# Gated slots ordered by token half in a fused attention and two-MLP kernel

**Trace summary.** One profiled execution on the slowest core, in us unless ns is written; L12 is line 12 of the kernel. 1 busy time (PEld: TensorE's weight loads), 2 busy tenths in 40 slices (PEclk: granted clock), 3 DMA queues, 4 the chain that ended last, 5 costly groups with the idle time before them and its releaser, 6 DMA issues.

```text
span 1402.8 us, 21723 instructions
## 1 busy us (share of the span) xinstructions
PE 1302.1 (93%) x8582; PEld 1090.2 (78%) x8582; DVE 985.6 (70%) x1364; ACT 444.2 (32%) x700; POOL 142.8 (10%) x132
## 2 busy tenths in 40 slices
PE   9988788888888896979889899999999999999999
PEld 7767677767677786958778788988888888888887
DVE  5687877768687873775858575586676677668666
ACT  5444344444445431424334343120111121012100
POOL 0103112121312010000000010110010020010000
PEclk9999999999999998989999999999999999999999
DMA  9697575666656479446061518964335545444401
GB/s 356 230 365 255 179 245 180 222 211 235 197 181 202 154 258 376 158 189 207 35 238 46 195 46 312 375 212 165 121 110 192 180 149 180 150 131 158 162 0 61
DMA packets 142421, 267.27 MB, mean 191 GB/s; under 512 B 11376, under 2 KB 49776, under 8 KB 140016
## 3 DMA queue, kind: packets, MB, share of 16 engines
q1 hardware_dynamic: 142320, 265.88, 54.7%
HBM read 186.12 MB, written 79.71 MB: 190 GB/s over the span
## 4 chain that ended last, share of the span: by engine, by line
PE 73%; DVE 11%; DMA 8%; issue 4%; ACT 2%; POOL 1%; SPq 1%; DVEq 0%; POOLq 0%; ACTq 0%
PE psum L1065 8%; PE psum L1067 8%; PE psum L1066 8%; PE psum L1006 6%; PE psum L1007 6%; PE psum L1008 6%; PE psum L1102 4%; PE psum L1103 4%; PE psum L1104 4%; PE psum L960 4%; PE psum L962 3%; PE psum L961 3%; DMA quarter<-h_scratch 2%; PE psum L909 2%; DVE g_s L1683 2%
## 5 line engine op out<-in xcount | busy, mean ns | idle before, releaser
L960 PE MATMUL psum<-a_hi,m_hi 128*128 128x288 f32 x768 | 240.4, 313 | 42.8 <-DVE a_lo L1530 19.8
L961 PE MATMUL psum<-a_lo,m_hi 128*128 128x288 f32 x768 | 229.9, 299 | 0.0
L962 PE MATMUL psum<-a_hi,m_lo 128*128 128x288 f32 x768 | 229.2, 298 | 0.0
L960 PEld LDWEIGHTS psum<-a_hi,m_hi 128*128 128x128 f32 x768 | 147.3, 192 | 88.0 <-DVE g_s L1683 29.3
L1006 PE MATMUL psum<-ring_hi,ow_hi 128*128 128x512 f32 (+1 forms) x420 | 159.0, 379 | 22.1 <-DVE ring_lo L1581 22.1
L1581 DVE TENSOR_TENSOR ring_lo<-quarter,ring_hi 128x1024 fp32r<-128x1024 f32 (+1 forms) x105 | 118.4, 1128 | 57.9 <-ACT ring_hi L1272 57.6
L1007 PE MATMUL psum<-ring_lo,ow_hi 128*128 128x512 f32 (+1 forms) x420 | 158.0, 376 | 0.0
L1008 PE MATMUL psum<-ring_hi,ow_lo 128*128 128x512 f32 (+1 forms) x420 | 157.7, 376 | 0.0
L1683 DVE SCALAR_TENSOR_TENSOR g_s<-g_s,psum 128x288 f32<-128x288 f32 x192 | 85.3, 444 | 102.1 <-ACT g_s L1356 102.0
L1272 ACT CAST ring_hi<-quarter 128x1024 fp32r<-128x1024 f32 (+1 forms) x105 | 101.5, 967 | 168.1 <-PE psum L1008 166.9
L961 PEld LDWEIGHTS psum<-a_lo,m_hi 128*128 128x128 f32 x768 | 147.7, 192 | 0.0
(11 more groups left out here) (202 smaller groups left out, 2534.8 us busy)
## 6 DMA issues: line engine op xcount, KB each, us to landing
h_scratch<-h_out SPq DMA_DIRECT2D x96, 288.0 KB, 4.1
quarter<-h_scratch SPq DMA_DIRECT2D x16, 1536.0 KB, 7.3
wa_hi<-w_scratch SPq DMA_DIRECT2D x70, 256.0 KB, 4.9
wa_lo<-w_scratch SPq DMA_DIRECT2D x70, 256.0 KB, 5.3
wb_hi<-w_scratch SPq DMA_DIRECT2D x70, 256.0 KB, 2.8
wb_lo<-w_scratch SPq DMA_DIRECT2D x70, 256.0 KB, 3.1
kT<-in_kT SPq DMA_DIRECT2D x8, 1152.0 KB, 7.3
v_sb<-in_v SPq DMA_DIRECT2D x8, 1152.0 KB, 8.8
```

What stands on the lines that cost most here:

```text
L960: nc.tensor.matmul(in_ps(n, which), hi, a2_hi[:, t, par, :], start=par == 0, stop=False)
L961: nc.tensor.matmul(in_ps(n, which), hi, a2_lo[:, t, par, :], start=False, stop=False)
L962: last = nc.tensor.matmul(in_ps(n, which), lo, a2_hi[:, t, par, :], start=False, stop=par == 1)
```

**Old kernel.**

| what | before |
|---|---|
| time, median of 3 | 1401.62 us |
| time of the profiled execution, its span | 1404.58 us, 1402.8 us |
| TensorE busy (matmul), VectorE, ScalarE | 1302.1 us, 985.6 us, 444.2 us |
| stretch 100 to 520 us (most of the gated slots): TensorE, VectorE, ScalarE busy | 360.32 us, 327.58 us, 182.93 us of 420 us |
| stretch 960 to 1402 us (third stage, after its start): TensorE busy | 439.34 us of 442 us |
| matmuls of the slots | first at 61.9 us, last at 565.6 us |
| matmuls of one slot back to back | one each 0.13 us (12 in 1.6 us) |
| store of `h`, issue to landing, median of 96; longest piece in the chain of waits | 4.1 us; 18.99 us, from 538.28 us |
| VectorE from 100 to 640 us: `z_lo` subtractions, `gram_lo`, `ssum` | 9.8, 2.5, 6.6 us |
| VectorE subtraction `m_lo` that follows each M | 1.22 us |
| jobs: store of `jw_lo`, load of `jw_raw`, in the chain of waits | 6.97 us, 6.21 us |

**Task.**

```
# q, k, v (8, 8, 576, 64), p (8, 8, 32, 64), all float32
p_packed = softmax(p k^T / 8) v                    # 32 packed rows for each head
x = softmax(q p_packed^T / 8) p_packed             # attention output, then (4608, 512)
xn = x / sqrt(mean(x * x) + 1e-6) * rms_g
g = xn @ w_gate                                    # w_gate, w_val (512, 1536)
h = silu(g) * (xn @ w_val)
y = h @ w_out                                      # (1536, 512)
out = ((y @ w1) * (y @ w2)) @ w3 @ w_out2          # w1, w2 (512, 1024), w3 (1024, 1024), w_out2 (1024, 512)
```

**Change tried.** The slots of a batch run all 12 column blocks of the first token half and then all 12 of the second; `h_out` holds two column blocks of one half and has four buffers for six, `g_s` three for two. The places of the attention items are new. The Z product is one float32 matmul for each parity, without the high and low parts; the sum of squares over partitions is a matmul against a column of 1/512. The first loads of the second stage are issued one for each second slot from slot 171. The fourth quarter of odd tiles has a buffer of its own (`other_last`), and that quarter is loaded at the start of the tile before. In the second stage's first position the subtraction `ring_lo` comes ahead of the token sums. Both gate products are on VectorE as before.

```diff
 RING = 3
-H_BUFS = 6
+H_BUFS = 4
+G_BUFS = 3
...
-WHEN = {("S1", 0): -38, ("S1", 1): -36, ("AT", 0): -32, ("AT", 1): -31, ("PV", 0): -30, ("PT", 0): -29, ("S2", 0): -27,
-        ("G", 0): -23, ("S2", 1): -19, ("Z", 0): -18, ("Z", 1): -13, ("SS", 0): -11,
-        ("M", 0): -14, ("M", 1): -12, ("M", 2): -6, ("M", 3): -3, ("M", 4): 1, ("M", 5): 5,
-        ("shift1", 0): -33, ("exp1", 0): -32, ("exp1", 1): -31, ("sums1", 0): -30,
-        ("shift2", 0): -25, ("exp2", 0): -24, ("sums2", 0): -24, ("norm2", 0): -23, ("inner", 0): -22, ("gram_split", 0): -21,
-        ("z_split", 0): -20, ("shift2", 1): -17, ("exp2", 1): -16, ("sums2", 1): -16, ("norm2", 1): -15, ("z_split", 1): -14,
-        ("a2_split", 0): -2, ("a2_split", 1): -1,
-        ("gain", 0): -18, ("parities", 0): -17, ("parities", 1): -12, ("inverse", 0): -9, ("scale", 0): -4}
-WHEN_SECOND = {("AT", 0): 0, ("AT", 1): 0, ("sums1", 0): 1, ("PV", 0): 1, ("PT", 0): 2, ("S2", 0): 3, ("shift2", 0): 5, ("G", 0): 5,
-               ("exp2", 0): 6, ("sums2", 0): 6, ("inner", 0): 6, ("norm2", 0): 7, ("gram_split", 0): 7, ("S2", 1): 8,
-               ("z_split", 0): 8, ("Z", 0): 9, ("shift2", 1): 10, ("exp2", 1): 11, ("sums2", 1): 11, ("norm2", 1): 12,
-               ("z_split", 1): 13, ("Z", 1): 14, ("SS", 0): 16, ("gain", 0): 9, ("parities", 0): 10, ("parities", 1): 15,
-               ("inverse", 0): 18, ("scale", 0): 21}
-WHEN_FIRST = {("M", 2): 1, ("M", 3): 3, ("M", 4): 5, ("M", 5): 8}
+WHEN = {("S1", 0): -47, ("S1", 1): -46, ("AT", 0): -42, ("AT", 1): -40, ("PV", 0): -39, ("PT", 0): -37, ("S2", 0): -33,
+        ("G", 0): -34, ("S2", 1): -23, ("Z", 0): -18, ("Z", 1): -15, ("SS", 0): -12, ("M", 0): -7, ("M", 1): -6,
+        ("M", 2): -4, ("M", 3): -2, ("M", 4): 2, ("M", 5): 3, ("shift1", 0): -45, ("exp1", 0): -43, ("exp1", 1): -43,
+        ("sums1", 0): -39, ("shift2", 0): -32, ("exp2", 0): -28, ("sums2", 0): -26, ("norm2", 0): -24, ("inner", 0): -30,
+        ("shift2", 1): -22, ("exp2", 1): -18, ("sums2", 1): -18, ("norm2", 1): -17, ("a2_split", 0): -4,
+        ("a2_split", 1): 2, ("gain", 0): -15, ("parities", 0): -17, ("parities", 1): -14, ("inverse", 0): -12,
+        ("scale", 0): -6}
+WHEN_SECOND = {("AT", 0): 0, ("AT", 1): 1, ("sums1", 0): 0, ("PV", 0): 1, ("PT", 0): 3, ("S2", 0): 4, ("shift2", 0): 5,
+               ("G", 0): 7, ("exp2", 0): 8, ("sums2", 0): 7, ("inner", 0): 7, ("norm2", 0): 8, ("S2", 1): 10, ("Z", 0): 9,
+               ("shift2", 1): 11, ("exp2", 1): 13, ("sums2", 1): 12, ("norm2", 1): 12, ("Z", 1): 14, ("SS", 0): 15,
+               ("gain", 0): 5, ("parities", 0): 8, ("parities", 1): 14, ("inverse", 0): 16, ("scale", 0): 19}
+WHEN_FIRST = {("M", 2): 0, ("M", 3): 1, ("M", 4): 3, ("M", 5): 5}
 KINDS = ("AT", "PV", "PT", "S1", "S2", "G", "Z", "SS", "M")
...
 AHEAD = (LAST - 4, LAST - 2)
+FIRST_LOADS = (("w", P1), ("h", 0), ("w", P7), ("h", 3), ("h", 1), ("w", P6), ("w", P4), ("h", 2), ("w", P5), ("w", P2), ("w", P3))
...
         mask = const("mask", [P, P])
...
         neg_half = const("neg_half", [TP, NT])
...
         rden1 = const("rden1", [P, 2])
-        ssum = const("ssum", [TP, NT])
         GROUPS2 = 2 * HALF // NP
...
                 ring_hi[n], ring_lo[n] = at(f"ring_hi{n}", [P, 2, BANK], F32R), at(f"ring_lo{n}", [P, 2, BANK], F32R)
+            with ExitStack() as st2:
+                other_last = alloc(st2)("other_last", [P, KH, BANK])
             wf_hi, wf_lo = at("wf_hi", [P, FC2, DM], F32R), at("wf_lo", [P, FC2, DM], F32R)
...
             at = alloc(st)
-            h_out = [at(f"h_out{i}", [P, S]) for i in range(H_BUFS)]
-            g_s = [at(f"g_s{i}", [P, HALF]) for i in range(2)]
+            h_out = [at(f"h_out{i}", [P, 2, HALF]) for i in range(H_BUFS)]
+            g_s = [at(f"g_s{i}", [P, HALF]) for i in range(G_BUFS)]
             ppTg = at("ppTg", [P, P])
...
+        def quarter_of(t, n):
+            return other_last if n == 3 and t % 2 else quarter[n]
         def h_in_dram(eng, b):
...
             def store_h(k):
-                b, f = divmod(k, FC)
+                b, s = divmod(2 * k, SLOTS)
+                t, f = divmod(s, FC)
+                first = S * b + HALF * t
                 sp.wait_ge(h_ready, 2 * k + 2)
-                sp.dma_start(h_dram[f][:, S * b:S * (b + 1)], h_out[k % H_BUFS][:]).then_inc(h_stored[k % H_BUFS], 16)
+                sp.dma_start(h_dram[f:f + 2, :, first:first + HALF].rearrange("f p n -> p f n"), h_out[k % H_BUFS][:]
+                             ).then_inc(h_stored[k % H_BUFS], 16)
...
                 h, k = ((0, 0), (1, 0), (0, 1), (1, 1))[n]
-                sp.dma_start(quarter[n][:, :, 0:width1(t)], h_quarters[k][:, :, tokens1(t, h)]).then_inc(quarter_loaded[n], 16)
+                if t:
+                    sp.wait_ge(quarter_loaded[n], 16 * t)
+                sp.dma_start(quarter_of(t, n)[:, :, 0:width1(t)], h_quarters[k][:, :, tokens1(t, h)]).then_inc(quarter_loaded[n], 16)
...
                     load_job(j)
-                if n == LAST - SLOTS:
+                if n == when("a2_split", 1, B - 1) + 1:
...
                     sp.wait_ge(job_stored, 32 * JOBS)
-                    load_ow(P1)
-                    load_ow(P7)
-                if n == when("M", PIECES - 1, B - 1) + 1:
-                    full(sp, "M", B - 1, PIECES - 1)
                     h_in_dram(sp, 0)
-                    for m in (0, 3, 1):
-                        load_quarter(0, m)
-                    load_ow(P6)
-                    load_quarter(0, 2)
-                    load_ow(P4)
-                    load_ow(P5)
-                    load_ow(P2)
-                    load_ow(P3)
+                later, odd = divmod(n - when("a2_split", 1, B - 1) - 1, 2)
+                if not odd and 0 <= later < len(FIRST_LOADS):
+                    kind, which = FIRST_LOADS[later]
+                    if (kind, which) == ("h", 0):
+                        full(sp, "M", B - 1, PIECES - 1)
+                    (load_ow if kind == "w" else lambda m: load_quarter(0, m))(which)
             store_h(FC * B - 1)
...
                 step0, more = Q * STEPS * t, t + 1 < TILES1
-                if t == 1:
+                if more:
+                    if t == 0:
+                        sp.wait_ge(val_done, LAST - 4)
+                    else:
+                        sp.wait_ge(t_lo_ready, step0)
+                    load_quarter(t + 1, 3)
+                else:
                     sp.wait_ge(val_done, LAST)
+                    sp.wait_ge(t_lo_ready, step0)
                     for n, part in enumerate((wf_hi, wf_lo)):
...
                         fetch_w12(0, i)
-                sp.wait_ge(t_lo_ready, step0 + 7 * STEPS)
-                if more:
-                    load_quarter(t + 1, 3)
-                else:
+                if not more:
+                    sp.wait_ge(t_lo_ready, step0 + 7 * STEPS)
                     for i in range(Q):
...
                                     pattern=[[-1, P]], channel_multiplier=1).then_inc(const_ready, 1)
...
             nc.gpsimd.memset(neg_half[:], -0.5).then_inc(neg_ready, 1)
...
                             last = nc.tensor.matmul(xy[par][cols, 0:HALF], ppT[rows, cols], qT[part][rows, c, :], start=True, stop=True)
-                if kind == "Z" and a:
-                    pe.wait_ge(z_lo_ready, 3 * (a - 1) + part + 2)
-                    for par in range(2):
-                        nc.tensor.matmul(xy[par][:, 0:HALF], gram_hi[:, par, :], z_hi[:, par, :], start=True, stop=False)
-                        nc.tensor.matmul(xy[par][:, 0:HALF], gram_hi[:, par, :], z_lo[:, par, :], start=False, stop=False)
-                        last = nc.tensor.matmul(xy[par][:, 0:HALF], gram_lo[:, par, :], z_hi[:, par, :], start=False, stop=True)
-                if kind == "Z" and a == 0:
+                if kind == "Z":
                     pe.wait_ge(gram_ready, a + 1)
...
                     for j in range(NT):
-                        last = nc.tensor.transpose(xy[j // 3][0:TP, j % 3 * P:(j % 3 + 1) * P],
-                                                   wsum[:].rearrange("p (i j) -> p j i", j=NT)[:, j, :], ident[:])
+                        last = nc.tensor.matmul(xy[0][0:TP, j:j + 1], wsum[:].rearrange("p (i j) -> p j i", j=NT)[:, j, :], mean[:],
+                                                start=True, stop=True)
                 if kind == "M":
...
                 b, s = divmod(n, SLOTS)
-                f, t = divmod(s, 2)
+                t, f = divmod(s, FC)
                 into(b, t, f, n)
...
-            def gram_split(a):
-                act.wait_ge(gram_ready, a + 1)
-                if a > 1:
-                    full(act, "Z", a - 1, 1)
-                nc.scalar.copy(gram_hi[:], gram[:]).then_inc(z_hi_ready, 1)
-            def z_split(a, t):
-                act.wait_ge(a2T_ready, 2 * a + t + 1)
-                if t:
-                    full(act, "Z", a, 0)
```

(83 more changed lines are left out.)

**After the run.** Faster: a run takes 3.3% less time than it did.

The change made the kernel faster: 1356.86 us (median of 4 runs, 1348.29 to 1363.02) against 1401.62 us, a ratio of 0.967 with a 95% interval of 0.9601 to 0.9739. The forecast was 1339 us, with a range of 1312 to 1376 us.

A forecast was written before the change was run, and what follows sets the result against it. TensorE was taken to set the time, with only its idle time in the first two stages to win: 14 + 27 + 22 = 63 us, from 1401.6 to about 1339 us, 8 times in 10 between 1312 and 1376 us.

The forecast's parts named there:

- Only the first two stages can gain, and what they gain is TensorE's idle time: TensorE is busy nearly all of the unchanged third stage, so only its idle time in stages one and two can go.
- the three terms: Gains forecast from the wait on `h_out`, the second stage's tile starts and the slots' waits: 14, 27 and 22 us.
- The burst of loads that held up a store of `h`: Near 550 us: loads spread over 21 slots remove an 11.4 us `h_out` wait and about 3 us of slow matmuls, 14 us.
- The fourth quarter's late load: Second stage's four tile starts: 22.1 us of waits and slow clock after, 32 us less about 5 us for crowding, 27 us.
- The waits inside the slots: First stage: 19.8 us on `a_lo` and part of the `sc` and gate waits go; 22 us, as job chains bind more.
- The products' own cost: The fp32 Z product was to cost TensorE some microseconds more.
- The way to the slower side: Unready inputs and late stores with 8 `h_out` slots: 0.35 us on each of 192 slots, 67 us, about 1410 us; slower 0.06.

**Why the prediction was right, and where it was off.**

**Only the first two stages can gain, and what they gain is TensorE's idle time: right on the stages, not complete on the time.** The third stage took 546.7 us before and 546.4 us after. TensorE's idle time fell by 54.0 us, but its busy time rose by 11.7 us, of which the forecast counted only some microseconds. By the traces of the kernel before, the one with the load part alone and the kernel after, the three terms, forecast 14, 27 and 22 us, came to 11.8, 21.5 and 8.7 us, 42.0 us for 63 us: each was too large, most of all the third.

**The burst of loads that held up a store of `h`, forecast 14 us: right, 2 us too large.** Before, a store of 288 KB issued behind the burst of first loads landed after 18.99 us, where the median is 4.1 us; TensorE stood 11.4 us, and its clock in the stretch from 550 to 560 us was 0.50 of full speed, the lower of its two levels. With the loads issued one for each second slot and the slots left as before, the first matmul of the second stage came 11.8 us earlier. The Trainium skill, "DMA: Bandwidth & Descriptors", section "Queues, rings and completion order", says that each DMA engine consumes the descriptors of one ring in order. By that rule the store's descriptors are taken up only after those of the loads issued ahead of it on the same rings, and the trace agrees with its 18.99 us.

**The fourth quarter's late load, forecast 27 us: right in kind, about 5 us too large.** With the load part alone the second stage took 22.5 us less, with the whole change 21.5 us less. The prediction said that each of four tile starts waits for a fourth quarter that is loaded late. All four waits went, 22.1 us, and TensorE's busy time in the stage fell from 268.0 to 260.6 us, with a mean clock of 0.98 for 0.95. What takes 8.0 us back is a new wait inside the first tile:

```profile
562.31 0.55 PE L1012 MATMUL psum<-ring_hi,ow_hi 128*128 128x256 f32 x1 [8.05 <-DVE ring_lo L1554]
```

The prediction allowed 5 us for loads that still crowd the transition. They do crowd it, by a way that it didn't name, which the chain of waits of the kernel after shows (start, us, what):

```profile
546.26 0.47 DVE h_out L1660
546.74 13.50 DMA h_scratch<-h_out
...
560.82 0.63 ACT ring_hi L1268
561.47 0.70 DVE ring_lo L1554
562.31 0.55 PE psum L1012
```

The first copy of a `y` block writes memory that `h_out` used, so ScalarE waits until the last store of `h` has landed. It was issued behind the last of the paced weight loads and landed after 13.50 us. The cast that TensorE needs comes after that copy in ScalarE's program. These are the copies, first of the kernel before and then of the kernel after:

```profile
571.06 0.58 ACT L1282 COPY y<-psum 128x512 f32<-128x512 f32 x1
```

```profile
560.34 0.58 ACT L1279 COPY y<-psum 128x512 f32<-128x512 f32 x1 [9.73 <-DMA h_scratch<-h_out]
```

Before, the burst was issued by 538 us and the last store at 567.3 us, and the copy at 571.06 us had nothing to wait for. With the load part alone the new wait is there too, 6.7 us, and it isn't with the loads put back as before. So the wait is a price of pacing the loads up to the last slots.

**The waits inside the slots, forecast 22 us: the step that missed, about half came.** The 19.8 us of waits on `a_lo`, the low part of the half-batch's input, went and those on `sc` fell from 12.8 to 3.2 us, as forecast. But with the loads already mended, the new slot order brought the second stage forward from 554.2 to 545.5 us, 8.7 us, and by the medians 13.4 us (1370.22 to 1356.86). TensorE's windows up to the second stage, first with the load part alone and then with the whole change (stretch, length, busy us, granted clock, DMA share, GB/s), show where the rest is:

```profile
62.00:554.20 492.20, 433.70 (x4321) 0.97 0.67 228
```

```profile
62.00:545.50 483.50, 450.15 (x4343) 0.96 0.69 232
```

Idle time fell by 25.2 us, even more than the 22 us forecast, but busy time rose by 16.5 us. Of that, 8.5 us are the new sum of squares (1.22 us in each of 7 batches) and 2.9 us the float32 Z products (0.21 us in each of 14), by the durations given below; for the rest, some 5 us, the lower clock is a likely cause, as an estimate. So taking waits that go as time won was one error.

The other is the jobs, which load, sum, split and store weights, one for each nine slots. The prediction said that their chain of loads and stores would bind more when slots get shorter, at nine slots of about 2.45 us, 22 us for a job; the period came to 23.9 us, for 24.7 us before. ScalarE's wait for the sums of the jobs rose from 16.4 to 52.2 us, and TensorE's wait on the gate from 11.5 to 23.9 us, in a few long stops. Before the longest, 6.5 us, a job's store, ready at 291.15 us, was issued at 298.51 us, as the norm's store and load come ahead of it on SyncE (what that costs was not tested); the stop left TensorE busy 0.42 us of 5 us and at a clock of 0.50 of full speed after it. When the chain was shortened by storing a job's low parts first and letting the next load wait for those alone, the kernel after gained 13.9 us, to 1342.99 us; the same edit gave the kernel before 5.2 us. With it TensorE was both idle and busy for less time up to the second stage: 21.8 us for 33.4 us, and 442.9 us for 450.2 us. The 13.9 us are of the size of the missing 9 to 13 us; but the medians' gain can lie between about 4 and 24 us, and a part of it was there to be had before, so how much of the miss is the job chain's stays open. Doing a job's casts one slot later, with the shortened chain, changed ScalarE's wait from 38.3 to 27.0 us and not the time (1341.61 us).

**The products' own cost: small for Z, and one item that wasn't counted.** A Z pair was six float32r matmuls in 1.03 us before (from 157.78 to 158.81 us) and is two float32 ones in 1.24 us after. The Trainium skill, "FP8 and Floating Point Precision", section "TensorE Precision Notes", gives four passes through the array for true fp32. By that an estimate is eight passes here for the six matmuls before; the trace agrees in direction, 1.24 us for 1.03 us. The sum of squares, which the prediction took only as relief for VectorE, holds TensorE 2.04 us for 0.82 us. In the kernel with the shortened job chain that cost nothing: with the six transposes and VectorE's reduction back TensorE was busy 6.4 us less and waited about as much more, and the time was 1342.51 against 1342.99 us. In the kernel after itself this was not run.

**The way to the slower side: half of it exists.** It named items that meet inputs not ready, and 8 slots in `h_out` for 12. (Its 67 us on top of 1339 us give 1406 us, not 1410 us.) ScalarE's longer waits at the jobs' casts are the first. The kernel after with the loads put back as before waited 22.7 us on `h_out` (its burst is also a little denser), where the kernel before waited 11.4 us, and it took 1402.65 us, 1.0 us less than that kernel. The paced loads take that cost away: in the kernel after no slot waits on `h_out`.

**The main cause of the measured outcome** is the load part: alone it takes 33.4 us of 1403.62 us off, while the new slots, places and products alone take 1.0 us off. The load part is three things, loads issued one for each second slot, a second buffer for the fourth quarter, and `ring_lo` ahead of the token sums, which were not timed apart. Together with the new slots they take 44.8 us, 10.4 us more than the parts add up to; the paced loads also spare the new slots the 11.3 us more of waiting on `h_out` that the burst costs them. What is left open is what limits the slots once the job chain is shortened: neither 1.2 us less of TensorE's work in each batch nor 11 us less of ScalarE's waits for the jobs' sums moved the time.

**What to carry to other kernels.**

Before counting the waits of one engine as gain, look for a chain of loads, sums and stores with a fixed number of steps in each period, and compare its length with the period that would be left; here the jobs came one in 23.9 us, where the forecast needed nine slots in about 22 us. Count also what the change adds to that engine's own work: here 25.2 us of idle time went and 16.5 us of busy time came. Pace loads that share a queue with stores on which a small buffer depends, and do it before the buffer is cut: with 8 slots of buffer for 12 and a slightly denser burst the wait was 22.7 us for 11.4 us. Leave the last store of a stage free of loads when the next stage waits for it: loads paced up to the last slot held it for 13.50 us, and TensorE waited 8.0 us in the first tile, where it had not waited before.

**What the runs showed of the hardware.**

The kernel after ran from 1348.29 to 1363.02 us, a spread of 14.7 us, where the kernel before spread over 5.3 us in 4 runs and, beside the experiments, over 8.8 us in 14 (1399.77 to 1408.60). The granted clock goes with it: its four runs had 0.991, 0.988, 0.985 and 0.982 with spans of 1346.5, 1349.6, 1361.2 and 1360.5 us. With the shortened job chain the spread was 0.9 us, but in its two variants, with the old sum of squares and with the casts one slot later, it was 6.0 and 7.8 us; with the load part alone it was 4.5 us, and with the new slots and the old loads 11.3 us in 10 runs. The trace, of the run of 1362.32 us, shows stops of TensorE of up to 6.5 us with the clock at the lower of its two levels behind them; that such stops are what spreads the time was not tested.

Six float32 matmuls against a single column took 2.04 us and six transposes of the same tiles 0.82 us. The trace records the first as 12 matmuls and the second as 6. So a result of one column was no cheap way to sum over partitions here, as far as TensorE's own time goes.
